# Routing between two stages: early choice for 20 of 24 tiles, token table summed apart from the gates

### Which function is being tuned?

```python
y = retention(q, k, v)                       # 4 batches, 8 heads, 768 tokens, width 64
x = y as [3072, 512]
h = x @ w_in                                 # 512 -> 2048
g = (a0 + a1*h + a2*h*h + a3*h*h*h) / (1 + |b0|*|h| + |b1|*h*h + 1e-6)
x = g @ w_out                                # 2048 -> 512
logits = x @ w_gate + modality_bias[modality_id]        # 8 experts
e_idx = argmax(logits); gate = softmax(logits)[e_idx]
for e in range(8):                           # each token goes to one expert
    out[e_idx == e] = gate * (relu(x[e_idx == e] @ w1[e]) @ w2[e])   # 512 -> 1024 -> 512
```

### What was edited?

VectorE chooses the experts of the first 20 tiles before it copies the last four tiles' logits, and chooses for the last four behind them. The 24 slot matmuls sum the token alone (32 columns, before 96); `slot_token` is released by a semaphore of its own and GpSimd gathers on that. The gates are computed, laid out and summed behind it (two halves of 12 matmuls of 64 columns on TensorE, one before and one behind the first transposes), and ScalarE waits for them before its first `high_rows(1)`. TensorE gets two more idle-filling matmuls before the last transposes, and five in place of six behind the slot sums. The waits for the last stores move from GpSimd, where they used counts loaded behind the last scatter, to SyncE, which has the `used` flags in registers since the tables were ready; the DVE steps for `halves` go. GpSimd loads its `used` flags once, ahead of block 22.

```diff
 # SyncE, behind load_experts
+            def block_stored(j):
+                sp.wait_ge(e_out[j % 2], 16 * (j // 2 + 1))
+                if j + 3 <= BLOCKS:
+                    sp.wait_ge(rows_in[(j + 3) % 2], 16 * ((j + 3) // 2 + 1))
+            sp.wait_ge(table_ready, 1)
+            used = [of_block(sp, used_of, j, 1) for j in range(TILES, BLOCKS)]
+            for j in (TILES - 2, TILES - 1):
+                block_stored(j)
+            for j in range(TILES, BLOCKS):
+                with sp.If(used[j - TILES] > 0):
+                    block_stored(j)
+            sp.sem_inc(all_stored, 1)
 # TensorE
             pe.wait_ge(act_done, opened(GROUPS * FT))
+            for _ in range(2):
+                nc.tensor.matmul(bank_last[GC - 1][:, 0:2 * P], ident, cst[:, 0:2 * P], start=True, stop=True)
             for c in range(GC):
                 pe.wait_ge(x2_copied, opened(TILES - GC + c + 1))
...
-                m = nc.tensor.matmul(banks[2][:, 0:3 * 32], r_in_slot[:, t, :],
-                                     r_payload[:, t].rearrange("p a b -> p (a b)"),
-                                     start=(t == 0), stop=(t == TILES - 1))
+                m = nc.tensor.matmul(banks[2][:, 0:32], r_in_slot[:, t, :], r_payload[:, t], start=(t == 0), stop=(t == TILES - 1))
             m.then_inc(slots_summed, 1)
-            keep_busy(6)
+            keep_busy(5)
+            def sum_gates(half):
+                pe.wait_ge(gates_laid, half + 1)
+                for t in range(half * TILES // 2, (half + 1) * TILES // 2):
+                    m = nc.tensor.matmul(banks[1][:, 64:128], r_in_slot[:, t, :], r_gates[:, t].rearrange("p a b -> p (a b)"),
+                                         start=(t == 0), stop=(t == TILES - 1))
+                if half == 1:
+                    m.then_inc(gates_summed, 1)
+            sum_gates(0)
...
+            transpose_rows(0, 0, 1)
+            sum_gates(1)
             pe.wait_ge(table_ready, 1)
-            transpose_rows(0, 0, 1)
             product_up(0)
 # ScalarE
             act.wait_ge(table_ready, 1)
+            act.wait_ge(gates_ready, 1)
             high_rows(1)
 # GpSimd
-            pool.wait_ge(table_ready, 1)
-            pool.wait_ge(x2_stored, opened(16 * TILES))
+            pool.wait_ge(tokens_ready, 1)
...
             gather(2)
+            pool.wait_ge(table_ready, 1)
...
-            counts = [pool.value_load(halves[0:1, n:n + 1], min_val=TILES // 2, max_val=16) for n in range(4)]
-            for s, count in zip((*e_out, *rows_in), counts):
-                pool.wait_ge(s, 16 * count)
-            pool.sem_inc(all_stored, 1)
 # VectorE
-            for c in range(GC):
-                copy_logits(GROUPS - 1, c)
+            dve.wait_ge(mm2_done, opened(at(GROUPS - 1, FT, 8)))
+            dve.wait_ge(logit_copied, opened(TILES - GC))
+            choose(slice(0, TILES - GC))      # max, is_equal, key, min, onehot of these tiles
+            step(nc.vector.memset(r_expert[:], 0.0))
+            for c in range(GC):
+                copy_logits(GROUPS - 1, c)
+            dve.wait_ge(logit_copied, opened(TILES))
+            choose(slice(TILES - GC, TILES))
...
-            done(nc.vector.reciprocal(r_gate[:], r_gate[:]))
-            done(nc.vector.tensor_copy(r_gate_hi[:], r_gate[:]))
-            step(nc.vector.tensor_copy(r_values[:, :, 1], r_gate_hi[:].bitcast(F32)))
-            step(nc.vector.tensor_tensor(r_values[:, :, 2], r_gate[:], r_gate_hi[:].bitcast(F32), ALU.subtract))
             done(nc.vector.tensor_tensor(r_in_block[:], ...
...
-                nc.vector.tensor_tensor(r_payload[:, ts],
-                                        r_in_block[:, ts].unsqueeze(2).to_broadcast([P, SUM_TILES, 3, 32]),
-                                        r_values[:, ts].unsqueeze(3).to_broadcast([P, SUM_TILES, 3, 32]),
+                nc.vector.tensor_tensor(r_payload[:, ts], r_in_block[:, ts],
+                                        C("tokenid")[:, ts].unsqueeze(2).to_broadcast([P, SUM_TILES, 32]),
                                         ALU.mult).then_inc(payload_ready, 1)
+            dve.wait_ge(slots_summed, 1)
+            nc.vector.tensor_scalar(slot_token[:], banks[2][:, 0:32], NOBODY, None, ALU.add).then_inc(tokens_ready, 1)
+            # then: exp's sum, reciprocal, high and low part of the gate, r_gates in two halves (gates_laid),
+            # the expert, opens, parity and used tables (without halves), table_ready
...
             low_rows(0)
+            dve.wait_ge(gates_summed, 1)
+            done(nc.vector.tensor_copy(slot_gate[:], banks[1][:, 64:96]))
+            nc.vector.tensor_tensor(slot_gate[:], slot_gate[:], banks[1][:, 96:128], ALU.add).then_inc(gates_ready, 1)
             split_low(dve, 2, 0, 0, VECTOR_PIECES[2])
```

More of the change, by code:

```diff
@@ L111, in rational_moe_kernel @@
         used_of = sb("used_of", [P, 32], I32)
-        halves = sb("halves", [P, 4], I32)
         bias_sb = sb("bias_sb", [P, TILES, E])
@@ L242, in rational_moe_kernel @@
         slots_summed = sem("slots_summed")
+        tokens_ready = sem("tokens_ready")
+        gates_laid = sem("gates_laid")
+        gates_summed = sem("gates_summed")
+        gates_ready = sem("gates_ready")
         table_ready = sem("table_ready")
@@ L304, in rational_moe_kernel @@
         r_in_slot = sb("r_in_slot", [P, TILES, P], F32R, routing)
-        r_payload = sb("r_payload", [P, TILES, 3, 32], F32R, routing)
+        r_payload = sb("r_payload", [P, TILES, 32], F32R, routing)
+        r_gates = sb("r_gates", [P, TILES, 2, 32], F32R, routing)
         r_in_block = sb("r_in_block", [P, TILES, 32], F32, routing)
-        r_values = sb("r_values", [P, TILES, 3], F32, routing)
         r_gate_hi = sb("r_gate_hi", [P, TILES], F32R, routing)
+        r_values = sb("r_values", [P, TILES, 2], F32, routing)
+        sb("wout_used", [P, 24], F32, routing)
         r_max = sb("r_max", [P, TILES], F32, routing)
@@ L329, in rational_moe_kernel @@
         r_opens = sb("r_opens", [P, 32], F32, routing)
-        r_halves = sb("r_halves", [P, 4], F32, routing)
-        r_halves_i = sb("r_halves_i", [P, 4], I32, routing)
         routing.close()
@@ L1022, in block_step @@
                 scatter(j)
-            for j in range(TILES):
+            for j in range(TILES - 2):
+                block_step(j)
+            used = [of_block(pool, used_of, j, 1) for j in range(TILES, BLOCKS)]
+            for j in range(TILES - 2, TILES):
                 block_step(j)
             for j in range(TILES, BLOCKS):
-                with pool.If(of_block(pool, used_of, j, 1) > 0):
+                with pool.If(used[j - TILES] > 0):
                     block_step(j)
-            counts = [pool.value_load(halves[0:1, n:n + 1], min_val=TILES // 2, max_val=16) for n in range(4)]
-            for s, count in zip((*e_out, *rows_in), counts):
-                pool.wait_ge(s, 16 * count)
-            pool.sem_inc(all_stored, 1)
         @block.vector
@@ L1187, in done, with choose, per_tile @@
                 dve.wait_ge(routing_step, steps[0])
[L1189 to L1196, removed]
-            dve.wait_ge(logit_copied, opened(TILES))
[L1198 to L1206, removed]
+            def choose(ts):
+                n = ts.stop - ts.start
+                def per_tile(a):
+                    return a[:, ts].unsqueeze(2).to_broadcast([P, n, E])
+                done(nc.vector.tensor_reduce(r_max[:, ts], logits[:, ts], AX_X, ALU.max))
+                done(nc.vector.tensor_tensor(r_key[:, ts], logits[:, ts], per_tile(r_max), ALU.is_equal))
+                done(nc.vector.scalar_tensor_tensor(r_key[:, ts], r_key[:, ts], -float(E),
+                                                    C("expert").unsqueeze(1).to_broadcast([P, n, E]), ALU.mult, ALU.add))
+                done(nc.vector.tensor_reduce(r_min[:, ts], r_key[:, ts], AX_X, ALU.min))
+                done(nc.vector.tensor_tensor(r_onehot[:, :, ts].rearrange("p e t -> p t e"), r_key[:, ts], per_tile(r_min),
+                                             ALU.is_equal))
+            dve.wait_ge(mm2_done, opened(at(GROUPS - 1, FT, 8)))
[4 more added lines that the diff above has]
+                copy_logits(GROUPS - 1, c)
+            dve.wait_ge(logit_copied, opened(TILES))
+            choose(slice(TILES - GC, TILES))
             dve.wait_ge(mask_ready, 2)
@@ L1211, in _ @@
                 .then_inc(running_ready, 1)
[L1212 to L1216, removed]
+            nc.vector.tensor_tensor(r_shift[:], logits[:], r_max[:].unsqueeze(2).to_broadcast([P, TILES, E]), ALU.subtract)\
+                .then_inc(shifted_ready, 1)
             dve.wait_ge(counts_ready, 1)
@@ L1242, in _ @@
                 ts = slice(i * SUM_TILES, (i + 1) * SUM_TILES)
-                done(nc.vector.tensor_tensor(r_in_slot[:, ts],
+                step(nc.vector.tensor_tensor(r_in_slot[:, ts],
```

(22 more changed lines are left out.)

### What does the profiler show before the change?

The page is one execution under the profiler, slowest core; times in us unless marked ns, Lnnn a source line. Parts: engine busy times, 40 slices in busy tenths (PEclk is TensorE's granted clock), DMA queues, the critical chain, the costliest instruction groups (busy, mean ns, idle before and its releaser), DMA issues.

```text
span 1078.0 us, 19503 instructions
## 1 busy us (share of the span) xinstructions
PE 1036.5 (96%) x5958; PEld 847.6 (79%) x5959; DVE 704.7 (65%) x741; ACT 536.6 (50%) x850; POOL 694.1 (64%) x505
## 2 busy tenths in 40 slices
PE   7889999999999999999999999789999999999995
PEld 5667878888888888888888887668888888888884
DVE  6799987788878887888788875652433424344221
ACT  3666575557555755575557666142433414334211
POOL 3599889878987898789878999243424334244111
PEclk9899999999999999999999999689999999999998
DMA  8511111121111111111101005244505143350100
GB/s 333 201 40 45 74 40 40 42 77 40 39 42 75 39 39 44 72 39 39 45 33 39 1 1 195 85 147 154 196 23 195 43 181 104 128 195 29 40 28 17
DMA packets 29816, 87.18 MB, mean 81 GB/s; under 512 B 4300, under 2 KB 4428, under 8 KB 27216
## 3 DMA queue, kind: packets, MB, share of 16 engines
q1 hardware_dynamic: 21152, 67.77, 17.5%
q0 software_dynamic: 4880, 12.59, 3.4%
q10 hardware_dynamic: 3744, 6.33, 1.6%
HBM read 76.19 MB, written 13.89 MB: 84 GB/s over the span
## 4 chain that ended last, share of the span: by engine, by line
PE 90%; DVE 3%; ACT 2%; POOL 1%; DMA 1%; issue 1%; SPq 0%; ACTq 0%; DVEq 0%; POOLq 0%
PE bank L545 23%; PE bank L555 16%; PE bank L688 15%; PE bank L710 15%; PE bank L559 8%; PE bank L697 2%; PE bank L483 2%; PE bank L514 2%; PE bank L584 1%; PE bank L672 1%; PE bank L522 1%; PE bank L510 1%; DMA win_raw<-in_moe_w_in 1%; DVE work L1088 1%; PE bank L574 1%
## 5 line engine op out<-in xcount | busy, mean ns | idle before, releaser
L1088 DVE RECIPROCAL work<-work 128x256 f32<-128x256 f32 x192 | 328.5, 1731 | 47.1 <-POOL work L939 47.0
L939 POOL TENSOR_TENSOR work<-work 128x512 f32<-128x512 f32 x96 | 143.5, 1495 | 59.4 <-ACT work L768 59.2
L555 PE MATMUL bank<-wout_hi,g_hi 128*128 128x512 f32 x384 | 156.5, 407 | 1.0 <-issue 1.0
L999 POOL DMA_INDIRECT out<-e_y_sb,slot_token x29 | 29.6, 1019 | 193.3 <-ACT e_y_sb L891 192.2
L555 PE MATMUL bank<-wout_lo,g_hi 128*128 128x512 f32 x384 | 151.1, 394 | 0.0
L951 POOL TENSOR_TENSOR g_lo<-work,g_hi 128x512 fp32r<-128x512 f32 x96 | 128.7, 1340 | 17.9 <-ACT g_hi L783 17.9
L944 POOL TENSOR_TENSOR work<-work 128x512 f32<-128x512 f32 x96 | 131.7, 1372 | 8.8 <-ACT work L776 7.7
L947 POOL TENSOR_TENSOR work<-work 128x512 f32<-128x512 f32 x96 | 131.0, 1365 | 7.5
L783 ACT CAST g_hi<-work 128x512 fp32r<-128x512 f32 x96 | 60.0, 625 | 152.0 <-DVE work L1098 152.0
L688 PE MATMUL bank<-w_parts,x_hi 128*128 x464 | 123.7, 399 | 2.9 <-DVE x_lo L1277 2.9
L710 PE MATMUL bank<-w_parts,h_hi 128*128 x464 | 118.2, 397 | 2.1 <-DVE h_lo L1284 2.1
(11 more groups left out here) (146 smaller groups left out, 1711.0 us busy)
## 6 DMA issues: line engine op xcount, KB each, us to landing
raw<-in_moe_w SPq DMA_DIRECT2D x16, 2048.0 KB, 8.5
att<-in_heads SPq DMA_DIRECT2D x20, 1024.0 KB, 4.8
x_scratch<-tile_rows ACTq DMA_DIRECT2D x24, 256.0 KB, 2.3
win_raw<-in_moe_w_in SPq DMA_DIRECT2D x8, 512.0 KB, 12.4
wout_raw<-in_moe_w_out SPq DMA_DIRECT2D x8, 512.0 KB, 14.9
first_att<-in_heads SPq DMA_DIRECT2D x6, 512.0 KB, 9.4
att<-in_heads SPq DMA_DIRECT2D x2, 512.0 KB, 5.6
rows<-x_scratch,slot_token POOLq DMA_INDIRECT x32, 3.4
```

Of the source, the lines that this page charges most:

```text
L555: nc.tensor.matmul(acc[c][:], g_hi[:, f % 2, c * P:(c + 1) * P], wt[:, f, :], start=(f == 0 and n == 0), stop=False)
L939: nc.gpsimd.tensor_tensor(h_den[:, s], h_den[:, s], h_q2[:, s], ALU.add).then_inc(den_ready, 1)
L1088: nc.vector.reciprocal(den, den).then_inc(recip_done, 1)
```

### What were the times without the change?

| what | us |
|---|---|
| median of three runs | 1080.54 |
| the profiled execution's own time | 1079.92 |
| its span in the trace | 1078.0 |
| TensorE busy | 1036.5 (96% of the span) |
| last down product's last matmul ends (about) | 668.6 |
| last logits copied (VectorE) | 677.66 |
| slot table written | 696.92 |
| first gather issued | 697.92 |
| first block's rows transposed from | 701.59 |
| first up product: start, length in the chain of waits | 704.10, 7.85 |
| second up product, the same work, length | 5.74 |
| last scatter issued (1.02 long) | 1068.73 |

### Faster or slower?

New time over old: 0.9973, so close to no change.

The kernel after the change took 1075.74 us, median of 17 runs (1073.90 to 1077.72), beside 1078.24 us for the kernel before in its 17 runs (1075.54 to 1082.18). The ratio is 0.9973, 95% interval 0.9965 to 0.9981: 2.9 us less (0.0027 of 1078.24), 2.0 to 3.8 by the interval. The profiled execution took 1074.60 us with a span of 1072.7.

What follows compares the result with a forecast made beforehand. The bound was one serial chain from last logits to first up product, with TensorE working without pause behind it. Terms gave about 5 us less without the clock, 8 to 9 with it, likeliest 7.3: 1073.2 us, range 1070.2 to 1076.8.

Steps and rivals of the forecast that it cites:

- the end of the program: At the kernel's end, SyncE's waits save perhaps 0.4 us, since the last scatter's landing hides most of GpSimd's loads.
- the tables need about 5.4 us behind the tokens, under the 7.2 us that the first product takes to start: Between slot table and first up product: the moved tables take about 5.4 us, within the product's 7.2 us start time.
- The gain up to the slot table: Between counts and slot table, gate steps (0.8 us), smaller payloads (2.1) and shorter sums (2.0) go: 4.9 us less.
- The sums of 32 columns: Behind the last payload, 32 columns and one step bring the slot table after an estimated 1.25 us, 2.0 us less.
- The clock term: Before the last transposes, two new matmuls close the pause and keep the clock up: about 3.1 us more, 60 in 100.
- the early choice of experts: Ahead of the counts: worth little alone; shows if the clock stays up, within the about 3.1 us more.
- The part of the first product's 2.1 us at the low clock: At the first up product: if the clock stays up, part of the 2.1 us lost at the low clock returns.
- The second half of the gate sums: Between the first transposes and the first product: makes the product up to 0.5 us late at the low clock.
- The way to end slower: Gate work keeps VectorE and TensorE late, clock low over three or four products, 2.1 us each plus delay: about 1083 us.

### Why was the prediction right or wrong?

The measured 1075.74 us lies in the range of 1070.2 to 1076.8 and the direction was right, but the forecast was 7.3 us less and 2.9 were measured. That it lies in the range is luck twice over. The forecast set out from 1080.54, the median of three executions; over 17 the kernel before takes 1078.24, and 2.9 us below 1080.54 would have been outside. And a large term failed while a small one was worth far more than its price.

**The main cause of the measured gain is the end of the program.** With the waits for the last stores moved to SyncE, and nothing else changed, the kernel took 0.9980 of the time (0.9971 to 0.9989), 2.2 us less; with all of the routing's changes and the old end it took 0.9998 (0.9987 to 1.0009), nothing. The traces hold a small third part, 0.9 us over the products between the second and the last, that only kernels with both changes have; its cause is open. The prediction gave the end 0.4 us, since the landing of the last scatter hides GpSimd's loads. That is about what the waits themselves gained: the last wait was over 2.9 us behind the scatter's instruction before (1069.75 to 1072.6), 2.5 after (1067.40 to 1069.9). The missing piece was GpSimd's drain at the end of the program, 5.06 us. It used to begin only at 1072.7, when those waits were over; now it begins at 1066.5, while the last scatter's instruction runs, and covers the landing. From the last scaled copy to the end: 10.80 us before, 7.85 after.

**The step that failed: "the tables need about 5.4 us behind the tokens, under the 7.2 us that the first product takes to start."** They took 9.7 us (688.95 to 698.65). Their price was a sum of VectorE's steps as if it were alone, and as that it was right: with GpSimd held back they took 5.1 us. Moved behind the slot table, they meet GpSimd's two low parts of `w2`, which start when the first two gathers are issued. Before, these began at 700.44, when the tables had long been there. `expert_of`, 0.18 us before, took 4.77 us, from 693.15 until GpSimd was through at 697.88. Everything behind it slid: the semaphore for the tables, the low part of the first block's rows (`x_lo`), TensorE's register loads. The first product came 11.68 us behind the slot table instead of 7.37, 4.3 us later. The stall, and no slowness of the step, is the cause: with GpSimd's two operations made to wait for the tables, `expert_of` took 0.18 us and the kernel 0.9925 (0.9896 to 0.9953). With GpSimd left alone and the tables made ahead of the tokens, the product started 7.47 us behind the slot table and the kernel took 0.9944 (0.9924 to 0.9964).

The Trainium skill, "SBUF — State Buffer", section "Who interferes with whom", says that VectorE and GpSimd share one pair of SBUF ports as an exclusive lock: a VectorE instruction with two inputs in SBUF, or one such as `tensor_scalar` in a two-port mode, blocks in full until a GpSimd instruction that began first is done, and one with a single SBUF input outside those modes does not. This case's trace agrees in both halves: `expert_of` at 4.77 us behind GpSimd's 4.66, and `x_lo`, with one input in PSUM, at 0.69 us amid it (in the kernel with the tables moved). The trace leaves one thing open and adds one. It does not record the mode, and it puts the start of `expert_of` 0.07 us ahead of GpSimd's, so that GpSimd had the ports first is argued from the durations. What it adds: the two GpSimd operations followed each other and VectorE did not get in between them.

**The gain up to the slot table,** from fewer elements in the payloads and no gate steps ahead of it, was foreseen well. From the counts to the slot table it was 14.94 us before and 10.72 after, 4.2 saved where 4.9 were forecast. The part that was mis-sized is the last one. The sums of 32 columns were priced at less than those of 96, but at the low clock a matmul of 32 columns took TensorE 0.22 us beside 0.25 with 96, a round of six 1.30 us against VectorE's 1.14. TensorE fell behind, and the slot table was written 1.9 us behind the last payload's end rather than 1.25.

**The clock term, 3.1 us at 60 in 100,** was to come from two filling matmuls that close a pause ahead of the last logits. It has no ground in them. Without them the kernel took 0.9964 (0.9953 to 0.9975), no slower than with them, and the logits' matmuls took 3.75 us against 3.74. With them they once took 5.27 at a granted clock of 0.50; without them, in the kernel before, once 5.08 and, with only the end changed, once 3.75. One trace before the change had been read as what the kernel always does. Counted from the last step that the change leaves alone, the profiled slot table came 6.24 us sooner than before; about 1.1 of this are chance, since beside an execution of the old routing whose logits ran at the full clock it is 5.1. Of these, 4.2 are the gain above and 0.9 came ahead of the counts. That is what the early choice of experts brought with the clock up. The part of the first product's 2.1 us at the low clock that the forecast hoped for did not come back: it took 8.16 us, before 7.85.

**The second half of the gate sums** between the first transposes and the first product, priced at up to 0.5 us, cost nothing while VectorE was stalled. With GpSimd held back and the clock at 0.50, it was on the chain with 2.40 us.

**The way to end slower** that the prediction named, gate work that keeps VectorE late and the clock low over three or four products, was the right place, though the gate work did not do it: VectorE was late by GpSimd. Of the first products only one was at the low clock (8.16 us against 7.85 before), but the lateness alone, 4.3 us, was enough to return most of the routing's gain. The last product of all also ran partly at the low clock, 7.34 us against 5.74, which nobody had in the sum; one other trace of eight has it.

### What carries over to other kernels?

A step that is moved must be priced beside what the other engines run at its new time: look in the timeline for GpSimd operations like the two here (both operands in SBUF, 4.66 us together) that would overlap VectorE's new place, and put VectorE's small table steps ahead of them, which brought 3 us here. An engine with a slow drain, here GpSimd with 5.06 us, should get no waits at the end that another engine can do. A base of three executions was 2.3 us high here; a forecast of a few microseconds needs more. A clock seen in one trace of a stretch with pauses is one draw; before a filler is credited or charged, look at the same stretch in several executions.

### What was unexpected of the hardware?

- GpSimd's drain at the end of the program took 5.06 us when its queue had been waiting, and 6.00 us when begun under the last scatter, whose instruction lasts 1.02 us (5.1 us from the scatter's end); ScalarE's took 0.08 us and SyncE's 0.01. All eight traces show one of these two figures.
- A VectorE instruction of 0.18 us waited 4.6 us for GpSimd, across two GpSimd operations; three traces with that order have it at 4.77 or 4.78 us.
- At the granted clock of 0.50 a matmul with a new 128x128 weight took 0.22 us with 32 columns, 0.20 with 64 (12 in 2.40 us) and 0.25 with 96 (6 in 1.51 us).
- With TensorE's clock full for over 300 us, a pause of 2.1 us ahead of the last product was followed by a clock near 0.50 in two traces (7.34 and 7.36 us) and by the full clock in six (5.72 to 5.77).
